# Attention scores by half-height products, other first loads, four weight buffers and later subtractions in a fused attention, MLP and expert kernel

**Profile.** One profiled execution on the slowest core, in us unless ns is written; L12 is line 12 of the kernel. 1 busy time (PEld: TensorE's weight loads), 2 busy tenths in 40 slices (PEclk: granted clock), 3 DMA queues, 4 the chain that ended last, 5 costly groups with the idle time before them and its releaser, 6 DMA issues. The chain is left out here.

```text
span 1094.8 us, 20715 instructions
## 1 busy us (share of the span) xinstructions
PE 1052.5 (96%) x5695; PEld 897.9 (82%) x5696; DVE 608.2 (56%) x1253; ACT 471.9 (43%) x1069; POOL 377.7 (34%) x403
## 2 busy tenths in 40 slices
PE   5999799999999999999999799999999999999997
PEld 3777689888989989889887588888888888888885
DVE  4999765658577587585786743333333333333212
ACT  4877455453454544534547223333333433333221
POOL 3555356412222122122231333333343333334322
PEclk9999899999999999999999989999999999999999
DMA  8677632100000000005006333423343333411112
GB/s 192 156 178 179 208 72 68 49 1 1 29 0 0 29 0 29 0 0 183 1 13 219 125 125 112 172 101 137 102 155 118 136 134 108 172 60 64 63 57 64
DMA packets 99167, 98.78 MB, mean 90 GB/s; under 512 B 70205, under 2 KB 70461, under 8 KB 99136
## 3 DMA queue, kind: packets, MB, share of 16 engines
q1 hardware_dynamic: 89376, 67.45, 20.4%
q0 software_dynamic: 9760, 30.94, 8.0%
HBM read 79.49 MB, written 19.92 MB: 91 GB/s over the span
## 5 line engine op out<-in xcount | busy, mean ns | idle before, releaser
L1420 POOL TENSOR_TENSOR g_lo<-gate,g_hi 128x384 fp32r<-128x384 f32 x95 | 97.6, 1027 | 301.7 <-ACT g_hi L947 301.7
L480 PE MATMUL psH<-x_hi,w_lo 128*128 128x384 f32 x384 | 133.0, 346 | 5.3 <-DVE gate L1202 2.7
L987 ACT ACTIVATE h_hi<-psY 128x512 fp32r<-128x512 f32 x80 | 43.5, 595 | 205.2 <-PE psY L809 205.2
L480 PE MATMUL psY<-w_hi,h_lo 128*128 (+1 forms) x320 | 130.1, 407 | 1.7 <-DVE h_lo L1247 1.7
L481 PE MATMUL psH<-x_lo,w_hi 128*128 128x384 f32 x384 | 129.8, 338 | 0.0
L480 PE MATMUL psH<-w_hi,xe_lo 128*128 (+1 forms) x320 | 129.4, 404 | 0.3 <-DVE xe_lo L1242 0.3
L482 PE MATMUL psH<-x_hi,w_hi 128*128 128x384 f32 x384 | 129.4, 337 | 0.0
L481 PE MATMUL psY<-w_lo,h_hi 128*128 (+1 forms) x320 | 126.7, 396 | 0.0
L1258 DVE SCALAR_TENSOR_TENSOR res<-psY,table,acc 128x512 f32<-128x512 f32 x37 | 27.8, 751 | 176.9 <-PE psY L482 88.7
L482 PE MATMUL psY<-w_hi,h_hi 128*128 (+1 forms) x320 | 125.8, 393 | 0.0
L482 PE MATMUL psH<-w_hi,xe_hi 128*128 (+1 forms) x320 | 125.5, 392 | 0.0
(11 more groups left out here) (203 smaller groups left out, 2124.9 us busy)
## 6 DMA issues: line engine op xcount, KB each, us to landing
xT<-in_w SPq DMA_DIRECT2D x32, 1024.0 KB, 5.4
out<-zero SPq DMA_DIRECT2D x18, 256.0 KB, 3.4
y_rows<-y_sb SPq DMA_DIRECT2D x6, 768.0 KB, 3.5
w_raw<-in_w_in SPq DMA_DIRECT2D x16, 256.0 KB, 3.3
y_sb<-in_w_out SPq DMA_DIRECT2D x16, 256.0 KB, 2.6
q_raw<-in_q SPq DMA_DIRECT2D x40, 96.0 KB, 2.5
k_raw<-in_k SPq DMA_DIRECT2D x40, 96.0 KB, 2.6
v_raw<-in_v SPq DMA_DIRECT2D x28, 128.0 KB, 2.7
```

The lines of the kernel that those rows point to most:

```text
L480: nc.tensor.matmul(psum, s_lo, m_hi, start=start, stop=False)
L987: nc.scalar.activation(h2[0][:, 4 * i:4 * i + 4, :], eT[:, 4 * i:4 * i + 4, :], ACT.Copy).then_inc(h_hi, 1)
L1420: nc.gpsimd.tensor_tensor(g2[1][:, f % 2, :], gate[:, f % 2, :], g2[0][:, f % 2, :], ALU.subtract).then_inc(glo_done, 1)
```

**Starting point.**

| | us |
|---|---|
| median of 3 runs | 1092.83 (1092.52 to 1095.15) |
| the profiled execution | 1096.59 |
| its span, first to last instruction | 1094.8 |
| PE busy in it | 1052.5 (96%) |
| DVE, ACT, POOL busy | 608.2, 471.9, 377.7 |

**Task.**

```python
# attention: batch 4, 8 heads, 576 positions, head size 64, all float32
scores = scale * np.matmul(q, k.transpose(0, 1, 3, 2))
masks = window of 32 (heads 0 to 3) or window of 32 * 4, every 4th position (heads 4 to 7)
scores = np.where(masks, scores, -1e9)
scores = scores - scores.max(-1)
attn = np.exp(scores); attn /= attn.sum(-1) + 1e-9
x = (attn @ v) as rows of 2304 tokens x 512
# MLP: w_in is 512 x 2048, w_out 2048 x 512
h = x @ w_in
y = (h * np.cos(h)) @ w_out
# experts: 8, each 512 x 1024 and 1024 x 512; two per token
logits = y @ w_gate + np.log1p(np.exp(y @ w_noise)) * noise
top2 = the two largest; weights = softmax of their logits
out[token] += weight * (np.maximum(y[token] @ w1[e], 0) @ w2[e])
```

**Change tried.** In attention:

- `kT` holds each pair's keys once. A score product is taken per head, of the 64 partitions of that head, 128 columns wide, the two heads of a pair one after the other and into different banks of PSUM. The mask is added in four products of 256 columns. DVE copies the keys in one instruction, takes all maxima in one instruction, negated, and the scaling moves to ACT's copy of the queries.
- ACT issues the loads of k of the first two steps, SP those of q; the mask has a load of its own, and the other constants are loaded at the end of the first batch. `bfc` is cast at the end of DVE's attention. POOL zeroes 32 columns of `kT` and not all.
- `w_raw` has four buffers. The load, rounding and subtraction of `w_in` are in steps 2 to 5 of a batch and not in 0 to 3, and a load waits for the subtraction of the batch before.

At the start of the experts:

- DVE waits for a new semaphore `x_sent` before `part(QUANTA)`; the gather of tile 4 raises it when POOL has handed it out.
- PE's `transpose_x(0)` comes two products later, `transpose_x(1)` one gate earlier, `transpose_h(0)` is cut in halves around a gate, and `transpose_x(4)` comes after five chunks of the second product and not three.
- On ACT `first_part(0, 0)` comes after chunk 14's `g_hi`; on DVE `low_x(2)` comes before `route(LAST, link, 8)`.

```diff
-        kT, qT = at_free(1, [("kT", [P, PAIRS, 2, WINDOW + S]), ("qT", [P, PAIRS, S]),
+        kT, qT = at_free(1, [("kT", [P, PAIRS, WINDOW + S]), ("qT", [P, PAIRS, S]),
-        mask = sb("mask", [TQ, 3, 4 * TK], BF16)
+        mask = sb("mask", [TQ, 3, 2 * TK], BF16)
-        w_raw = sb("w_raw", [P, 2, WCH])
+        w_raw = sb("w_raw", [P, QUANTA, WCH])
...
+            def load_w(b, n):
+                if not isinstance(b, int) or b > 0:
+                    sp.wait_ge(wlo_done, QUANTA * (b - 1) + n + 1)
+                sp.dma_start(w_raw[:, n, :], w_in_v[:, b, n * WCH:(n + 1) * WCH]).then_inc(w_loaded[n], 16)
...
+            load_rows(sp, 0, 0, q, q_raw)
+            sp.dma_start(bf_raw[0:TQ, 2 * P:], const[0:TQ, at["mask"][0]:at["mask"][1]]).then_inc(mask_in, 16)
+            load_rows(sp, 0, 1, q, q_raw)
+            for t in range(2, NT):
+                if t >= 3:
+                    free_qk(t)
+                for src, raw in ((q, q_raw), (k, k_raw)):
+                    load_rows(sp, 0, t, src, raw)
+                load_v(0, t - 2)
+                load_w(0, t - 2)
+            load_v(0, NT - 2)
+            load_v(0, NT - 1)
             sp.dma_start(small[:], const[:, at["iota"][0]:at["one"][1]]).then_inc(cst, 16)
+            sp.dma_start(bf_raw[:, 0:2 * P], const[:, at["before"][0]:at["ones"][1]]).then_inc(cst, 16)
             with sp.Fori(1, B) as b:
                 for t in range(NT):
+                    free_qk(b * NT + t)
+                    for src, raw in ((q, q_raw), (k, k_raw)):
+                        load_rows(sp, b, t, src, raw)
+                    load_v(b, t)
+                    if t >= 2:
+                        load_w(b, t - 2)
...
-            nc.gpsimd.memset(kT[:], 0.0).then_inc(zeroed, 1)
+            nc.gpsimd.memset(kT[:, :, 0:WINDOW], 0.0).then_inc(zeroed, 1)
...
-                    for g, kind in enumerate((int(u == 0), (1, 2, 0)[u % 3])):
-                        bank = psS[0:TQ, u % 2, g, :]
-                        nc.tensor.matmul(bank, identb[0:TQ, 0:TQ], mask[:, kind, :], start=True, stop=False)
-                        for pr in range(2):
-                            pair = 2 * g + pr
-                            x = nc.tensor.matmul(psS[0:TQ, u % 2, g, pr * 2 * TK:(pr + 1) * 2 * TK],
-                                                 qT[:, pair, u * TQ:(u + 1) * TQ],
-                                                 kT[:, pair, :, u * TQ:u * TQ + TK],
-                                                 start=False, stop=(pr == 1))
-                        x.then_inc((s_half, s_done)[g], 1)
+                    for e in range(2):
+                        for g, kind in enumerate((int(u == 0), (1, 2, 0)[u % 3])):
+                            nc.tensor.matmul(psS[0:TQ, u % 2, e, g * 2 * TK:(g + 1) * 2 * TK], identb[0:TQ, 0:TQ],
+                                             mask[:, kind, :], start=(g == 0), stop=False, skip_group_check=True)
+                    for pair in range(PAIRS):
+                        for e in range(2):
+                            x = nc.tensor.matmul(psS[0:TQ, u % 2, e, pair * TK:(pair + 1) * TK],
+                                                 qT[e * D:(e + 1) * D, pair, u * TQ:(u + 1) * TQ],
+                                                 kT[e * D:(e + 1) * D, pair, u * TQ:u * TQ + TK],
+                                                 start=False, stop=(pair == PAIRS - 1), skip_group_check=True)
+                    x.then_inc(s_done, 1)
...
-                    for g in range(2):
-                        dve.wait_ge((s_half, s_done)[g], s)
-                        x = nc.vector.reduce_max(mx[:, u % 2, g * 4:g * 4 + 4],
-                                                 psS[0:TQ, u % 2, g].rearrange("p (h k) -> p h k", k=TK), AX_X)
-                    x.then_inc(mx_done, 1)
-                    dve.wait_ge(mx_done, s)
-                    nc.vector.tensor_scalar(nbias[:, u % 2, :], mx[:, u % 2, :], -float(D) ** -0.5, None,
-                                            ALU.mult).then_inc(nb_done, 1)
+                    dve.wait_ge(s_done, s)
+                    nc.vector.reduce_max(nbias[:, u % 2, :],
+                                         psS[0:TQ, u % 2].rearrange("p g (h k) -> p (g h) k", k=TK), AX_X,
+                                         negate=True).then_inc(nb_done, 1)
...
+            load_rows(act, 0, 0, k, k_raw)
+            load_rows(act, 0, 1, k, k_raw)
...
                         if f == FC - 1:
                             second(i, FC - 4)
                             second(i, FC - 3)
-                            transpose_x(0)
...
                     if f == FC - 1:
                         second(i, FC - 2)
+                    if last and f == FC - 1:
+                        transpose_x(0)
...
             first_product(0, (1,))
             gate_y(LAST, 0, 0)
+            transpose_x(1)
             gate_y(LAST, 1, 1)
-            transpose_x(1)
+            transpose_h(0, (0,))
             gate_y(LAST, 2, 0)
-            transpose_h(0)
+            transpose_h(0, (1,))
...
-            second_product(2, range(0, 3))
+            second_product(2, range(0, 5))
             transpose_x(4)
-            second_product(2, range(3, FC2))
+            second_product(2, range(5, FC2))
...
             low_h(2)
+            dve.wait_ge(x_sent, 1)
             part(QUANTA)
             part(QUANTA + 1)
...
                 nc.gpsimd.indirect_dma_start(to, None, rows, bass.IndirectOffsetOnAxis(idx_x[:, 0:1], 0),
-                                             bounds_check=end, oob_is_err=False).then_inc(x_in, 16)
+                                             bounds_check=end, oob_is_err=False,
+                                             engine_sem=x_sent if isinstance(g, int) and g == EARLY else None
+                                             ).then_inc(x_in, 16)
```

More of the change, by code:

```diff
@@ L192, in attention @@
         pt_done = sem("pt_done"); pt_evac = sem("pt_evac"); pv_done = sem("pv_done"); o_evac = sem("o_evac")
-        w_loaded = [sem(f"w_loaded{i}") for i in range(2)]
+        w_loaded = [sem(f"w_loaded{i}") for i in range(QUANTA)]
         whi_done = sem("whi_done"); wlo_done = sem("wlo_done")
@@ L208, in _, with load_v @@
             sp.dma_start(ident[:], const[:, at["ident"][0]:at["ident"][1]]).then_inc(ident_in, 16)
[L210 to L221, removed]
+            def load_v(b, t):
                 if not isinstance(b, int) or b > 0:
-                    sp.wait_ge(pv_done, s - NT + 1)
+                    sp.wait_ge(pv_done, b * NT + t - NT + 1)
                 p0 = WINDOW if t == 0 else 0
@@ L267, in split_w_in @@
             def split_w_in(b, t):
-                part = slice(t * WCH, (t + 1) * WCH)
-                pool.wait_ge(whi_done, 4 * b + t + 1)
-                nc.gpsimd.tensor_tensor(win[1][:, b, part], w_raw[:, t % 2, :], win[0][:, b, part],
+                n = t - 2
+                part = slice(n * WCH, (n + 1) * WCH)
+                pool.wait_ge(whi_done, QUANTA * b + n + 1)
+                nc.gpsimd.tensor_tensor(win[1][:, b, part], w_raw[:, n, :], win[0][:, b, part],
                                         ALU.subtract).then_inc(wlo_done, 1)
@@ L431, in _, with exps @@
                 step(B, t)
+            dve.wait_ge(cst, 32)
+            nc.vector.tensor_copy(bfc[:], bf_raw[:, 0:2 * P])
         @block.scalar
         def _(act):
-            def exps(u, heads):
-                for h in heads:
-                    x = nc.scalar.activation(prob[:, u % 3, h, :],
-                                             psS[0:TQ, u % 2, h // 4, (h % 4) * TK:(h % 4 + 1) * TK],
-                                             ACT.Exp, bias=nbias[:, u % 2, h:h + 1], scale=float(D) ** -0.5,
+            def exps(u, e):
+                for pair in range(PAIRS):
+                    h = 2 * pair + e
+                    x = nc.scalar.activation(prob[:, u % 3, h, :], psS[0:TQ, u % 2, e, pair * TK:(pair + 1) * TK],
+                                             ACT.Exp, bias=nbias[:, u % 2, e * PAIRS + pair:e * PAIRS + pair + 1],
                                              accum_out=rsum[:, u % 2, h:h + 1])
@@ L803, in second_product, with transpose_h @@
                         x.then_inc(e2_done, 1)
-            def transpose_h(g):
-                for i in range(2):
+            def transpose_h(g, halves=(0, 1)):
+                for i in halves:
                     pe.wait_ge(relu_done, 2 * g + i + 1)
@@ L939, in tile @@
                         turn(i, f + 1)
-                    if last and f == FC - 2:
-                        first_part(0, 0)
                     if last and f == FC - 1:
@@ L947, in tile @@
                     nc.scalar.activation(g2[0][:, f % 2, :], gate[:, f % 2, :], ACT.Copy).then_inc(ghi_done, 1)
+                    if last and f == FC - 2:
+                        first_part(0, 0)
                     if f == FC - 2 and not last:
@@ L1367, in _ @@
             early_weights()
```

(2 more changed lines are left out.)

65 lines of the change are left out of this document (33 added, 32 removed).

**Predicted.** PE was taken as the bound. Attention -12.2 and experts -8.9 sum to -21.1 us: from 1096.6 profiled to 1075.5, and 1071.7 as median, taken 3.8 less; range 1065 to 1081.

**Outcome.** New time over old: 0.9864, so faster.

The changed kernel takes **1079.43 us** (median of 4 runs, 1078.56 to 1079.81) against 1093.99 of the kernel before in the same comparison (4 runs, 1092.52 to 1096.27): a ratio of 0.9864, 95% interval 0.9843 to 0.9885. A second measurement, with the later experiments, gave 0.9870 (0.9854 to 0.9887). So the gain is 14.6 us by medians. The spans of the two profiled executions lie further apart, 1094.8 and 1077.5, that is 17.3. The forecast was 1071.7, 21.1 less than before, in a range of 1065 to 1081. The sign and the range held. The median lies 7.7 above the forecast, in two parts. By the spans, which the sum was made against, 3.8 us of gain are missing. The other 3.8 are the sum's last step, which took the median to lie 3.8 under the profiled execution: so it was before (1092.83 for 1096.59), but after the change the profiled execution took 1079.32 and is no slower than the median.

The account below looks back on a forecast made before the run.

Parts of the forecast that it names:

- the sum's last step: Whole kernel: from 1075.5 profiled to a median of 1071.7, taking the median to lie 3.8 us less.
- What bounds the kernel: PE is the limit; outside the MLP, tile 4's 8.3 us wait, attention's 4.57 us steps and the start matter.
- Start: Start of attention: seven issues by SP take 4.7, k lands in 2.6, step 1's transposes come 6.1 us earlier.
- SP's queue: Attention: 47 loads a batch at 0.55 each, 4.31 us a step, become the limit; k's last transposes 11.9 earlier.
- the ring: Attention step: transposes, DVE's copy and reciprocals, POOL's product take 4.3 us; limiting alone, at 4.21, attention gains 15.
- Scores: Attention's score block: 16 overlapping products take 1.0, with masks 1.4 us for 2.16; 0.7 gained behind the last load.
- rival A: Score products: heads don't overlap, block stays 2.16, ring 4.6; whole change -15.5 us, 1077.3; chance 0.12.
- rival C: Score block: mask and head form changes empty the array, 2.65 us more a step, about 1133; chance 0.04.
- DVE: Attention: one maximum of 1024 takes 1.2 us; DVE falls to about 3.6 a step, off the path.
- The wait before `part(QUANTA)`: Tile 4's gather: POOL's copy takes 0.2, PE's idle falls from 8.3 to 0.3 (-8.0), full clock returns 2.3 us.
- The 1.0 behind it: Experts behind tile 4's gather: later DVE work and POOL's held copy for tile 2's rows cost 1.0 us (0 to 2).

Follow-up runs that it names:

- The runs of the halves: Two kernels, one with only the changed attention, one with only the changed experts, the rest from the kernel before: 1087.63 and 1087.28 us.
- The heads in turn: Changed kernel with the score products of all pairs of one head first, then the other head's, not alternating: 1095.58 us, ratio 0.9999.
- the sums first: Changed kernel with DVE's sums (reciprocals) ahead of its copy of the transposed probabilities: 1082.48 us, ratio 0.9891.
- with the pairs: Changed kernel with DVE's sums ahead of its copy of the probabilities and `w_in` in loads of two pieces: 1083.99 us, ratio 0.9906.
- with the halves: Changed kernel with third-expert refills held, POOL's attention product in two halves of heads, and ACT issuing `w_in` loads in steps 0 and 1: 1078.47 us, ratio 0.9864.
- with the refills held: Changed kernel with SP's refills of the third expert's weights held until tile 3's second product is done: 1079.92 us, ratio 0.9867.
- with the wait taken out: Changed kernel without DVE's wait for `x_sent` before `part(QUANTA)`, PE's new order kept: 1085.19 us, ratio 0.9912.
- with attention alone: Changed attention with the MLP and experts of the kernel before: 1087.63 us, ratio 0.9927.

**Why the prediction was right or wrong.**

- **What bounds the kernel** held. The runs of the halves confirm attention and the experts: undone alone, each gives its gain back. The start was not run by itself.
- **Start**: right in kind; 5.0 for 6.1. The term that was mis-sized is the landing, "loads of k land in 2.6": the seven issues were out at 4.19 (4.7 forecast), but the last rows of q landed about 4.1 later, with the DMA engines' share at 0.63 up to 5 us and 1.08 from 5 to 10. The loads of k on ACT did not help here: with SP issuing all, the transposes are 0.2 later.
- **SP's queue, the term that failed**: -11.9 for k's last transposes became 115.03 - 107.74 = -7.3. "0.55 each" is right in the steady part (25.9 for a batch), and I had taken it from there alone and used it from the first microsecond. In the first 55 us single issues and pairs of 1.3 to 2.3 us stand in the queue: SP came to batch 1 1.5 late and lost 3.6 in it. Why they stretch is open. The steps between 28.07 and 62.89 average 4.97, the seven of them 4.8 more than at 4.29. That is the 2.8 that attention lacks, and more: without it attention would have gained an estimated 14, near the bound of -15 that the ring alone was given. Attention as a whole missed by 2.8 and not by 4.6 because the stretch behind k's last transposes was 2.1 shorter than before (0.3 forecast), and 0.9 of that lies behind the last transposes of probabilities, in a stretch that differs by 1.0 between two traces of the changed kernel (5.75 and 6.79): in part luck. For the steady steps the term was right by luck of two equal numbers, 4.31 for SP and 4.3 for the ring: there PE waits on POOL's product.
- **Scores**: overlap right, its size short. Priced by the product with the values at 1.0, measured 1.12 and with a gap of about 0.1 between masks and heads; the block is 1.65 for 1.4, off the path either way. The heads in turn show what rival A would have been: a step of 4.72 where I gave 4.6, and no gain of the whole where I gave it 1077.3, most of it for the half-speed start. Its sign was there in the rows: 0.87 for four transposes at 13.26, 0.55 for the same in the middle. I had not read it.
- **Array drain**, rival C: the weight loads of this line wait 4.6 us over 24 steps, 0.19 each, and not 2.65 a step. By the Trainium skill (TensorEngine Tiling (Array Packing), Tiling Modes) a change of mode drains TensorE; the gap is compatible with that, at a fourteenth of the price that I gave the rival.
- **DVE**: one maximum takes 1.22 (1.2 forecast). The second ring through the q transposes was missed; it does not decide in the change (4.28, by POOL's product), but it does with the heads in turn (4.72), with the sums first (4.50, alone and with the pairs) and, as I read it, with the halves (4.22).
- **The wait before `part(QUANTA)`**: -8.0 and -2.3 were right together, 10.5 measured; the copy took 0.19 for 0.2, the idle 0.2 for 0.3, the clock stayed at 1.00.
- **The 1.0 behind it**: the sum was short by 1.2, and for a wrong reason. I had POOL's copy for tile 2's rows held by DVE, and PE late on `h_lo`. The copy (612.10) was not held, and PE never waits for `h_lo` or `xe_lo` there. The issue of the gather behind it took 2.25 for about 1.05, with the refills held as well, and its rows came late beside the refills (DVE waits 3.04 for them, 0.55 with the refills held), yet PE had slack for it. What cost is the wait of 1.34 and some 0.6 around tile 5's transposes (0.28 of it ahead of them), 1.93 together, that go when the refills go.
- By the Trainium skill (SBUF — State Buffer, Summary: rules for kernel authors) the first to issue keeps the port. Here a POOL copy 0.02 ahead of DVE was not held (612.10), as that says; one 0.12 ahead (610.39 for 610.51) was held for 4.65 with the wait taken out, against it, and so was one 0.13 ahead before the change and with attention alone. The next index copy, issued inside the subtraction at 615.77, took 0.91, to its end. By the rule to the letter none of these holds would have been there, and the change would have had nothing to cure.

**What to carry to other kernels.**

A price for a queue's issue holds for the stretch it was read in: for a kernel's start read the issues of the start, or allow for a few of them taking 2 us. A single profiled execution that lies above its kernel's median does not tell that the next one will: take gains from like to like, span to span or median to median. Before taking work off one ring of a pipelined step, list the others by following PSUM and SBUF buffers back to who frees them, for here the ring through POOL (4.28), the ring through the q transposes (an estimated 4.2: 4.51 with the sums in it, less their 0.3) and PE's own work (3.98: 4.28 less its wait of 0.30) lay within 0.3 us of each other, and putting DVE's sums first cost 0.2 a step. Where a small copy on POOL shares its time with a large two-input operation on DVE, one semaphore that lets the copy and its gather go first was worth 6.4 us at its place and 4.6 to 6.7 of the whole.

**What the runs showed of the hardware that was not expected.**

- PE ran its records at nearly twice their later time up to 44 us with the heads in turn, hardly pausing from 8.35 on, while the granted clock was shown as 1.00; with the heads alternating this ended near 14 us, and in the kernel before near 17. So in these kernels a granted clock shown as 1.00 at the start does not mean full speed; the length of a known record does tell. Which property of the work ends it is open.
- PE can stand for 1.2 to 1.4 us with nothing shown to wait for: the wait at 625.59 came, as 1.20 to 1.41, in all nine executions in which the refills ran just ahead of it, and not in the two with them held.
- Issues of a load on SP stretch to 1.3 to 2.3 us, single or as a pair, a few times in the first 55 us, with no wait in the trace to show for it. Full DMA engines are not needed for it: their share was 0.91 to 1.01 beside one of them, 0.64 and 0.58 beside another, and 0.00 for the 3 us ahead of a third (2.35, heads in turn).
